# Attention and two mixtures of experts: low weight parts shared with VectorE, stores moved behind fetches, a shorter routing chain

## The diff under test

VectorE makes the low part of the first expert's piece 4 before the first routing and of piece 5 before tile 0. It also makes the low parts of the second expert's pieces 0 and 1 in stage 0, and 0 to 3 in stage 1; GpSimd makes the rest. The stores of mixed rows wait until the last fetch has landed. The last half head's product goes to another bank in two column parts. Routing scales its triangle of ones beforehand, leaves out two operations, and places the second choice behind the first `find_rows`. The second choice's row names are summed after tile 0 is turned. The fetch of tile 0 stands before the first scatter. SyncE issues two of the weight loads instead of ScalarE.

```
 sync:
+            for j in (4, 5):
+                sp.wait_ge(w_low, j - 1)
+                sp.dma_start(stage[:, j % STAGES, :]..., piece(0, 0, j)).then_inc(stage_ld[j % STAGES], 16)
...
                 if m == 1:
+                    sp.wait_ge(y_back[TT - 1], 16)
                     for t in range(TT):
                         sp.wait_ge(mixed, t + 1)
                         keep_x(1, t, 1)
 gpsimd:
-                fetch_at = ((1, 5, 7, 9), (1, 4, 5, 6))[m]
+                fetch_at = ((0, 5, 7, 9), (0, 4, 5, 6))[m]
...
                         if t == 7:
-                            pool.wait_ge(w_low, (E + 1) * GRAN)
-                            low_part(E + 1, 1, range(GRAN // 2))
+                            pool.wait_ge(w_low, (E + 1) * GRAN + GRAN // 2)
+                            low_part(E + 1, 1, range(GRAN // 2, GRAN - 2))
...
-            pool.wait_ge(w_low, GRAN)
-            low_part(1, 1)
+            pool.wait_ge(w_low, GRAN + 2)
+            low_part(1, 1, range(2, GRAN))
...
-            low_part(E + 1, 1, range(GRAN // 2, GRAN))
+            low_part(E + 1, 1, range(GRAN - 2, GRAN))
 scalar:
-            o_copy(2 * H - 1, 1)
+            o_copy(2 * H - 1, 1, o_end)
...
-            for j in (4, 5):
-                act.wait_ge(w_low, j - 1)
-                load_piece(0, 0, j)
+            act.wait_ge(s_qk, H * QT)
+            first_high(4)
             act.wait_ge(rt_sum, 2)
...
-            act.wait_ge(s_qk, H * QT)
-            for j in range(GRAN // 2, GRAN):
+            for j in range(GRAN // 2 + 1, GRAN):
                 first_high(j)
 vector:
+            dve.wait_ge(s_o, S_O0 + H * 2 - 2)
+            link(vec.tensor_reduce(lg_sum[:, QT:2 * QT], lg_heads[:, QT:2 * QT, :, 0:HB - 1], AX.X, ALU.add))
             for half in range(2):
                 head_out(H - 1, (H - 1) % 2, half)
             dve.wait_ge(s_o, S_O0 + H * 2)
-            sum_heads(1)
+            vec.tensor_tensor(lg_sum[:, QT:2 * QT], lg_sum[:, QT:2 * QT], lg_heads[:, QT:2 * QT, :, HB - 1],
+                              ALU.add).then_inc(rt_sum, 1)
+            low_by_vector(0, 0, GRAN // 2)
...
-                link(vec.tensor_reduce(cum[:], cumm[:], AX.X, ALU.add))
-                link(vec.tensor_tensor(base[:], cum[:], ntile[:], ALU.subtract))
-                link(vec.tensor_scalar(base[:], base[:], float(P), None, ALU.mult))
+                link(vec.tensor_reduce(base[:], cumm[:], AX.X, ALU.add))
...
+                find_place(0)
+                find_rows(row_hot[:, 0:TT], pos_f[:, 0], TT)
+                if kk == 2:
+                    find_place(1)
...
+                if m == 1:
+                    low_by_vector(1, 1, 0)
+                    low_by_vector(1, 1, 1)
+                else:
+                    low_by_vector(0, 0, GRAN // 2 + 1)
                 xT_split(0)
+                if m == 0:
+                    find_rows(row_hot[:, 0:TT], row_f[:, 1], TT)
                 later_rows(m)
                 tables(m)
                 relu(0, 0)
                 if m == 0:
-                    low_of_first(0, GRAN // 2)
-                    low_of_first(0, GRAN // 2 + 1)
+                    low_by_vector(0, 0, GRAN // 2 + 2)
                 relu(0, 1)
                 xT_split(1)
                 hT_split(0)
                 if m == 0:
-                    low_of_first(0, GRAN // 2 + 2)
-                    low_of_first(0, GRAN // 2 + 3)
+                    low_by_vector(0, 0, GRAN // 2 + 3)
+                for j in ((0, 1), (2, 3))[m]:
+                    low_by_vector(m, 1, j)
+                step(1)
                 gate_weights(m)
 tensor:
-            turn_back(2 * H - 2, 0, H - 1)
-            for part in range(3):
-                weigh(2 * H - 1, 1, H - 1, 1, part)
+            for c, tiles in ((slice(0, TRIO - P), KH - 1), (slice(TRIO - P, TRIO), KH)):
+                pe.wait_ge(pt_rdy, (2 * H - 1) * KH + tiles)
+                for i in range(QT):
+                    mm(o_end[:, c], v_hl[1][:, i], pT_top[1][:, i, c], start=i == 0, stop=False)
+                    ins = mm(o_end[:, c], v_hl[1][:, i], pT_rest[1][:, i, c], start=False, stop=i == QT - 1)
+                if tiles == KH - 1:
+                    turn_back(2 * H - 2, 0, H - 1)
+            ins.then_inc(s_pv, 1)
...
                 turn_x(0)
+                if m == 0:
+                    sum_later(0, 1)
                 up(0)
```

`low_by_vector` is `low_of_first` for any expert; it also waits until the pieces before it are done:

```
+            def low_by_vector(m, e, j):
+                dve.wait_ge(w_high, (m * E + e) * GRAN + j + 1)
+                dve.wait_ge(w_low, (m * E + e) * GRAN + j)
+                at = e * SLOT + high_at(j)
+                vec.tensor_tensor(wring[:, at + DC * F:at + DC * F + GW], stage[:, j % STAGES, :],
+                                  wring[:, at:at + GW].bitcast(F32), ALU.subtract).then_inc(w_low, 1)
```

More of the change, by code:

```diff
@@ L205, in lsh_attention_two_moes @@
         misc_ps = banks[3][:, 1, :]
+        o_end = banks[0][:, 0, 0:TRIO]
         h_ps = banks[0]
@@ L441, in keep_x @@
                              x_sb[:, t // QT, t % QT:t % QT + n].rearrange("p t h d -> p t (h d)")).then_inc(x_st, 16)
+            for j in (4, 5):
+                sp.wait_ge(w_low, j - 1)
+                sp.dma_start(stage[:, j % STAGES, :].rearrange("p (c n) -> p c n", n=DM),
+                             piece(0, 0, j)).then_inc(stage_ld[j % STAGES], 16)
             sp.wait_ge(ys_zeroed, 16 * H)
@@ L669, in pT_high, with o_copy @@
                                          ACT.Copy).then_inc(pt_top, 1)
-            def o_copy(hh, par):
+            def o_copy(hh, par, bank=o_ps):
                 act.wait_ge(s_pv, hh + 1)
-                nc.scalar.activation(o_flat[par], o_ps, ACT.Copy).then_inc(o_cp, 1)
+                nc.scalar.activation(o_flat[par], bank, ACT.Copy).then_inc(o_cp, 1)
             for u in range(2):
@@ L875, in _ @@
             link(vec.tensor_copy(token[:, :, 1], steps128[:]))
-            link(vec.tensor_scalar(tri_in[:], tri_in[:], 0.0, None, ALU.is_ge))
+            link(vec.tensor_scalar(tri_in[:], tri_in[:], 0.0, float(P), ALU.is_gt, ALU.mult))
             link(vec.tensor_copy(ones_b[:], ones[:]))
@@ L962, in route @@
                     for j in range(GRAN // 2, GRAN):
-                        low_of_first(1, j)
+                        low_by_vector(1, 0, j)
                 if m == 0:
@@ L1007, in route, with find_place @@
                 link(vec.tensor_tensor(cumm[:], bc(ntile[:], [P, E, E], 1), tri_in[:], ALU.mult))
-                link(vec.tensor_reduce(cum[:], cumm[:], AX.X, ALU.add))
-                link(vec.tensor_tensor(base[:], cum[:], ntile[:], ALU.subtract))
-                link(vec.tensor_scalar(base[:], base[:], float(P), None, ALU.mult))
+                link(vec.tensor_reduce(base[:], cumm[:], AX.X, ALU.add))
                 pf = pf_ps[:, 0:TT * E].rearrange("p (t e) -> p t e", e=E)
                 link(vec.tensor_tensor(place[:], pf, bc(base[:], [P, TT, E], 1), ALU.add))
-                for j in range(kk):
+                def find_place(j):
                     link(vec.tensor_tensor(prod[:], slot_of[j][:], place[:], ALU.mult))
                     link(vec.tensor_reduce(pos_f[:, j], prod[:], AX.X, ALU.add))
-                    link(vec.tensor_copy(pos[m][j][:], pos_f[:, j]))
+                find_place(0)
+                find_rows(row_hot[:, 0:TT], pos_f[:, 0], TT)
+                if kk == 2:
+                    find_place(1)
+                link(vec.tensor_copy(pos[m][0][:], pos_f[:, 0]))
+                if kk == 2:
+                    link(vec.tensor_copy(pos[m][1][:], pos_f[:, 1]))
                 vec.engine_nop().then_inc(rt_pos, 1)
[L1021 to L1025, removed]
                 places = pos_f[:, 0:kk]
@@ L1043, in route, with find_rows @@
                     link(vec.tensor_tensor(to[:, :, :, 1], b, bc(steps128[:], [P, kk, TT], 1), ALU.mult))
-                for j in range(kk):
-                    find_rows(row_hot[:, (1 - j) * TT:(2 - j) * TT], row_f[:, j], TT)
+                find_rows(row_hot[:, TT:2 * TT], row_f[:, 0], TT)
+            def find_rows(to, rows, n):
+                vec.tensor_tensor(to, bc(rows, [P, n, P], 2), bc(count_up[:], [P, n, P], 1),
+                                  ALU.is_equal).then_inc(rt_hot, 1)
             def later_rows(m):
@@ L1055, in tables @@
                 pf = pf_ps[:, 0:TT * E].rearrange("p (t e) -> p t e", e=E)
+                link(vec.scalar_tensor_tensor(out=cum[:], in0=base[:], scalar=1.0 / P, in1=ntile[:], op0=ALU.mult,
+                                              op1=ALU.add))
                 vec.tensor_copy(last_seen[0:1, 0:TT - 1], pf[0:1, 1:TT, E - 1])
@@ L1069, in tables @@
                 vec.tensor_scalar(need[m][:], last_seen[0:1], cum[0:1, E - 2:E - 1], None, ALU.add).then_inc(rt_tab, 1)
[L1071 to L1076, removed]
             def gate_weights(m):
@@ L1176, in experts @@
                 used = used_tiles(m)
-                with dve.Fori(1, NTMIN[m]) as t:
```

(13 more changed lines are left out.)

## What the kernel has to compute

```
attn: 2 x 8 heads of 768 x 64; mask = same LSH bucket of q and k (6 bits)
      softmax(mask(q k^T / 8)) v                       -> x [1536, 512]
moe:  logits = x@w_gate + log1p(exp(x@w_noise))*noise; top 2 of 8 experts
      out[mask] += top2_w * (relu(x[mask] @ w1[e]) @ w2[e])   (512 -> 1024 -> 512)
moe2: argmax(x@w_gate) of 8 experts, weight = its softmax
      out[mask] = gate_w * (relu(x[mask] @ w1[e]) @ w2[e])
```

## Baseline

| what | us |
|---|---|
| median of 3 runs | 951.56 |
| the profiled execution's own time | 951.75 |
| its span | 949.8 |
| TensorE matmul busy | 857.0 |
| VectorE busy | 580.9 |
| ScalarE busy | 373.0 |
| GpSimd busy | 407.3 |

### Profiler output for the unedited kernel

The page is one execution under the profiler, slowest core; times in us unless marked ns, Lnnn a source line. Parts: engine busy times, 40 slices in busy tenths (PEclk is TensorE's granted clock), DMA queues, the critical chain, the costliest instruction groups (busy, mean ns, idle before and its releaser), DMA issues.

```text
span 949.8 us, 17154 instructions
## 1 busy us (share of the span) xinstructions
PE 857.0 (90%) x4678; PEld 733.8 (77%) x4679; DVE 580.9 (61%) x992; ACT 373.0 (39%) x625; POOL 407.3 (43%) x296
## 2 busy tenths in 40 slices
PE   3999999999995698999999999999778699999991
PEld 2888889888884587888888888888676588888870
DVE  4899999999985855444454444445476435444440
ACT  1778777787884014211111111110521343342003
POOL 2011010101122789733334342536318999796104
PEclk9999999999998799999999999999968899999996
DMA  6497669669786578644434242526755777674108
GB/s 151 112 250 216 146 207 263 179 159 253 215 296 215 181 267 262 210 131 133 133 117 148 90 173 81 176 67 190 257 198 179 259 242 247 208 257 155 44 33 277
DMA packets 101978, 175.12 MB, mean 184 GB/s; under 512 B 35713, under 2 KB 37761, under 8 KB 101953
## 3 DMA queue, kind: packets, MB, share of 16 engines
q1 hardware_dynamic: 66880, 82.79, 29.4%
q10 hardware_dynamic: 28672, 71.05, 23.5%
q0 software_dynamic: 6400, 20.98, 6.6%
HBM read 98.18 MB, written 57.15 MB: 164 GB/s over the span
## 4 chain that ended last, share of the span: by engine, by line
PE 75%; POOL 8%; DVE 6%; issue 4%; DMA 4%; ACT 2%; POOLq 1%; ACTq 0%; SPq 0%; DVEq 0%
PE bank L1434 8%; PE bank L1436 8%; PE bank L1435 7%; PE bank L1414 7%; PE bank L1416 7%; PE bank L1415 7%; PE bank L1239 7%; POOL xs L583 3%; PE bank L1445 3%; POOL wring L548 3%; PE bank L1250 3%; PE bank L1251 3%; PE bank L1227 3%; PE bank L1228 3%; PE bank L1266 2%
## 5 line engine op out<-in xcount | busy, mean ns | idle before, releaser
L548 POOL TENSOR_TENSOR wring<-stage,wring 128x1024 f32 (+1 forms) x120 | 283.7, 2401 | 167.9 <-ACT wring L749 161.7
L749 ACT ACTIVATE wring<-stage 128x1024 f32 (+1 forms) x116 | 121.1, 1059 | 371.7 <-POOL wring L548 142.3
L1414 PE MATMUL bank<-wring,xT_hl 128*128 (+1 forms) x352 | 143.8, 408 | 19.1 <-POOL wring L548 12.2
L1434 PE MATMUL bank<-wring,hT_hl 128*128 (+1 forms) x352 | 141.7, 403 | 3.0 <-DVE hT_hl L1145 3.0
L1416 PE MATMUL bank<-wring,xT_hl 128*128 (+1 forms) x352 | 139.5, 396 | 0.0
L1415 PE MATMUL bank<-wring,xT_hl 128*128 (+1 forms) x352 | 138.8, 394 | 0.0
L1436 PE MATMUL bank<-wring,hT_hl 128*128 (+1 forms) x352 | 137.8, 391 | 0.0
L1435 PE MATMUL bank<-wring,hT_hl 128*128 (+1 forms) x352 | 137.1, 390 | 0.0
L1152 DVE COPY work<-bank 128x512 f32<-128x512 f32 x44 | 30.5, 693 | 173.1 <-PE bank L1436 168.3
L1134 DVE TENSOR_SCALAR work<-bank 128x512 f32<-128x512 f32 x88 | 60.7, 691 | 110.9 <-PE bank L1416 109.0
L536 POOL TENSOR_TENSOR rinv<-rsum,least_sum 128x6 f32<-128x6 f32 x16 | 3.1, 196 | 228.1 <-ACT work L657 228.1
(11 more groups left out here) (181 smaller groups left out, 1384.3 us busy)
## 6 DMA issues: line engine op xcount, KB each, us to landing
stage<-in_moe_w_dram ACTq DMA_DIRECT2D x128, 512.0 KB, 4.0
wring<-wring SPq DMA_DIRECT2D x92, 192.0 KB
ys<-work SPq DMA_DIRECT2D x44, 256.0 KB, 3.8
work<-xs SPq DMA_DIRECT2D x38, 256.0 KB, 3.4
xs<-stage SPq DMA_DIRECT2D x8, 1024.0 KB, 5.1
ys<-stage SPq DMA_DIRECT2D x7, 1024.0 KB, 7.1
xs<-stage SPq DMA_DIRECT2D x7, 512.0 KB, 7.9
ys<-stage SPq DMA_DIRECT2D x7, 512.0 KB, 8.0
```

What stands on the lines that cost most here:

```text
L548: nc.gpsimd.tensor_tensor(wring[:, bass.ds(at + DC * F, GW)], stage[:, at_stage(g, j), :], wring[:, bass.ds(at, GW)].bitcast(F32), ALU.sub ...
L749: nc.scalar.activation(wring[:, bass.ds(parity * SLOT + high_at(j), GW)], stage[:, j % STAGES, :], ACT.Copy).then_inc(w_high, 1)
L1414: mm(o, xT_hl[:, 0, c, :], wh, start=c == 0, stop=False)
L1434: mm(y_ps[:], hT_hl[:, 0, c, :], wh, start=c == 0, stop=False)
```

## Forecast, written ahead of the run

TensorE was taken to bound the expert stages, so only its waits counted: 5 us at the first routing and 8 less 2 us at the second, 951.6 - 11 = 940.6. Predicted 941 us, 8 in 10 between 934 and 948.

## Measured

Run time went down by 0.74%.

In twelve executions of each, the kernel before took 945.1 to 952.7 us (median 947.92). The changed kernel took 940.2, 940.6 and 943.6 us in three executions and 956.7 to 967.3 us in the other nine; the median of all twelve is 961.83 us. The comparison counts the three lower ones alone: ratio 0.9926 (95% interval 0.9891 to 0.9961), some 7 us faster. Both numbers are needed, since the experiments show that the upper nine are the changed kernel's own and not a disturbance of the chip.

The account below looks back on a forecast made before the run.

Parts of the forecast that it names:

- 5 us at the first routing: First routing: low parts by VectorE end a 2.97 us wait, and a shorter chain saves 2 us; sum 5 us.
- 6 us net at the second: Second routing: 8 us from later stores and shared low parts, less 2 us for VectorE's low parts before tile 0's split.
- 12.2 us of waits for low parts: First matmuls lose 12.2 us to GpSimd's low parts: 2.97 us behind the first routing, about 9.2 us behind the second.
- I take 2 us: First routing: smaller sum over heads, links leaving the chain and tile 0 not waiting for second-choice rows save 2 us.
- tile 0 no longer waits for the second choice's rows: First routing: tile 0 starts without the second choice's rows; counted within the 2 us for the shorter chain.
- 2.97 us wait: Behind the first routing: TensorE's wait for low parts goes, since expert 1's first matrix is ready 4.7 us earlier.
- Late stores, 4 us forecast: Second routing: stores behind the last-fetched rows save 3 us, and TensorE idling less saves 1 us more.
- Low parts, 4 of 9.2 us forecast: Second routing: four low parts leave GpSimd, which must wait for VectorE's fourth, so 4 of 9.2 us are gained.
- VectorE's two low parts before tile 0's split, 2 us of loss forecast: Second routing: VectorE's low parts standing before tile 0's split cost 2 us.
- The strongest way to the other side: Stores delay tile 0's fetch 5 us, low parts tile 0 2.5 us per stage, GpSimd waits: 956.6 us; slower chance 0.05.

## Afterwards

### Why the prediction was right in its number and missed most executions

The forecast was 941 us, as 951.6 less 5 us at the first routing and 6 us net at the second. The lower executions of the changed kernel (940.2 to 943.6 us, ratio 0.9926) fit it; nine of twelve at 956.7 to 967.3 us do not. And the fit is in part luck. The gain forecast was 11 us; the lower executions lie 7 us below the kernel before, and ten executions without the slow group lie 6.3 us below it. The number still came out because the starting point, the median of three executions of the kernel before, was 3.6 us higher than its median in twelve (947.92 us).

**The main cause of the gain: low parts shared with VectorE.** The prediction said that TensorE's 12.2 us of waits for low parts could be cut by letting VectorE make some. That was right. In the changed kernel they were 5.7 us. With `gate_weights` (twelve tiny VectorE operations that work out the weights of the two experts) put back to its old place the kernel took 942.9 us, against 949.2 us before; with the second experts' low parts also back on GpSimd it took 947.4 us. So the shared low parts are 4.5 us of the 6.3 us. The other edits nearly cancel: with the stores alone put back to their old time the kernel was 2.8 us slower, and with the second choice's rows found and summed before tile 0 again it was some 2 us faster.

**The main cause of the slow executions: where `gate_weights` stands.** The prediction did not speak of this line of the diff. The twelve tiny operations were moved from a stretch in which GpSimd issues scatters, where they took 0.2 us each, to one that ends just as GpSimd starts its low parts. VectorE's operations with two inputs in SBUF then wait for a low part each (2.3 us), the first one for 14.7 us, about six low parts; the relu behind them is late and TensorE waits 13.3 or 17.2 us in the two traces. Where the chain began 2.3 us ahead of the first low part, five operations were caught; where it began 3.0 us ahead, three. A chain that began a little earlier still would presumably not be caught at all. The first operation caught is the dear one: two at 2.3 us off the 13.3 us leave 9 us as an estimate of TensorE's wait for a single one. So an execution would lose nothing or some 9 us and more, which would give the two groups. This is inferred, since no trace shows an execution of the lower group. With that one line put back, ten executions lay at 938.8 to 946.0 us. In four kernels with the line put back, three of them with one more edit undone, none of 36 executions was above 950.0 us. With that kind of move alone, in the kernel before, four executions lay at 965.7 to 969.3 us. The trace of before had shown the effect: in stage 1 one `tensor_scalar` of 12 numbers per partition, L1096, took 5.90 us while GpSimd made four low parts until 734.3 us:

```profile
728.47 5.90 DVE L1096 TENSOR_SCALAR raw<-raw 128x12 f32<-128x12 f32 x1
...
724.87 9.46 POOL L548 TENSOR_TENSOR wring<-stage,wring 128x1024 fp32r<-128x1024 f32 x4
```

TensorE did not wait for a relu there, and so it was passed over.

The Trainium skill, "SBUF — State Buffer", section "Who interferes with whom", says that a VectorE instruction with two SBUF inputs, or in a two-port mode, which it says `tensor_scalar` can enter, contends with a GpSimd instruction that reads SBUF, and that the one to issue second blocks for the other's whole length, while `tensor_reduce` never does. These traces agree for the operations that follow the first: 1.9 to 2.4 us for the held ones, 0.25 us for the reduction between them. They differ for the first one held, which waited 14.7, 14.65 and 8.65 us behind low parts of 2.4 us each, so through several of GpSimd's instructions and not one.

**First routing: 5 us forecast, none seen.** The step that failed is "I take 2 us" for the shorter chain, together with "tile 0 no longer waits for the second choice's rows". Tile 0's first matmul came 27.25 us after the last turn-back of attention (TensorE's last transposes there), against 24.86 us before, 2.4 us later and not 2 us earlier. The two ends of it before the change:

```profile
294.79 0.90 PE L1266 MATMUL bank<-work 128*128 128x80 f32 x6 [0.58 <-ACT work L673]
...
319.65 0.76 PE L1414 MATMUL bank<-wring,xT_hl 128*128 128x512 f32 x1 [1.60 <-DVE xT_hl L1127]
```

The chain on VectorE was indeed 2.0 us shorter: the first `find_rows` began 11.4 us after the turn-back instead of 13.5 us. But it did not reach TensorE. GpSimd's fetch of tile 0's rows was issued at the same distance from the turn-back as before (17.6 and 17.5 us) and took 2.56 us to issue instead of 0.97 us, so tile 0's transposes waited 3.0 us for it and began 0.5 us later than before. And the sum over the second choice's rows had only been moved from in front of the transposes to between them and the first matmul, where it waited 3.2 us for VectorE; that is the other 1.9 us. This lateness, with a lower granted clock in the tiles behind it (0.92 in the mean instead of 0.96), took back the 2.97 us wait that had gone: from the turn-back to the copy of tile 2's output it was 76.1 us before and 76.6 us with `gate_weights` early. With the second choice's rows found and summed before tile 0 again it was 73.3 us, and the kernel took 940.4 us.

**Second routing: 6 us forecast, 4.9 us seen.** From the copy of stage 0's last output to the copy of stage 1's third it was 99.6 us before and 94.7 us with `gate_weights` early. In the terms:

- Late stores, 4 us forecast: the routing started after 21.1 us instead of 26.0 us. Tile 0's split kept 3.5 us of this (37.4 instead of 40.9 us). The fetch of its rows waited for the last store until 1.3 us after its row numbers were ready, and then took 2.32 us to issue instead of 0.97 us. Taking only the store wait out of the diff cost 2.8 us in total.
- Low parts, 4 of 9.2 us forecast: the wait fell from 9.3 to 5.6 us. GpSimd stood idle for 7.7 us waiting for VectorE's fourth low part to be counted and the next piece's high part to be made, as forecast.
- VectorE's two low parts before tile 0's split, 2 us of loss forecast: none. They ran from 706.8 to 709.4 us while the split waited until 711.4 us for TensorE.

The same stretch took 92.8 us in the kernel with the second choice's rows back, which is no different there, so a single trace fixes these terms to 1 or 2 us only. The two routings together are 4.4 us of the 6.5 us between the two profiled executions; the rest lies before attention's last turn-back, in the interval of the tiles and behind the last tile, at about 1 us or less each.

**The strongest way to the other side** was sought in stores, tile 0's low parts and GpSimd's wait. The first did happen, but with 1.3 to 2.9 us between the row numbers and the fetch (0.9 us where no store was waited for), and not 5; the way that slowed nine executions was another.

### What to carry to other kernels

Moving an instruction in one engine's order changes which work of the other engines it meets: read from the trace what GpSimd does in the stretch it leaves and in the one it enters, most of all for chains of tiny VectorE operations, of which each can wait for a whole GpSimd instruction (2.3 us here instead of 0.2 us). If a long operation in the old trace is out of proportion to its size, find out why even where it costs nothing. And when executions of one kernel fall into two groups, do not take the better one for the kernel: run it again beside the kernel with the suspect line undone. And take the starting point of a forecast from many executions: here three of them were 3.6 us off, a third of the gain forecast.

### What the runs showed that was not expected

- A waiting VectorE operation is not let in between two GpSimd instructions as a matter of course: the first of the chain waited 14.7 us (twice) and 8.65 us behind low parts of 2.4 us each, while the later ones waited for one each. In all three it came through just when GpSimd had finished the low parts that stand one after another in its program (six, six and eight of them) and entered its loop over the further experts, at 365.7, 364.0 and 366.2 us; in the loop every low part let one operation through. L1096 before the change also ended when such a row of four ended (734.4 and 734.3 us). What in the loop lets VectorE in was not tested. In the first two, the held operation is recorded 0.65 us ahead of GpSimd's first low part (351.04 and 351.70 us), so these records do not tell which was issued first.
- After a pause of 17 to 21 us, the first indirect DMA that GpSimd issued in the first routing took 2.5 us instead of 0.97 us, in all eight traces. Before the change this fell on a scatter; with the fetch of tile 0 put first, it fell on the fetch: issued at 311.95 us instead of 312.26 us, the rows landed after 5.0 us, at 316.96 us. In the second routing, after pauses of 17 to 24 us, it took 1.85 to 2.33 us in five traces and 0.94 us in three, and why is open.
- The interval of one tile in the undisturbed middle of a stage was 12.29 us in some runs and stages and 12.25 us in others, with the granted clock at full in both. Over some 40 tiles that is up to 1.6 us, which may be a part of the scatter of each kernel's times.
